# Attention with one score layout, transposed probabilities, and a new order of stages over two pairs of heads

### What is the reference?

```python
# q, k, v: (4, 8, 576, 64), f32
block_i, block_j = pos[:, None] // 64, pos[None, :] // 64
scores = np.where(block_i >= block_j, q @ k^T / 8, -1e9)
attn = exp(scores - max(scores)); attn = attn / (sum(attn) + 1e-9)
x = (attn @ v) with the 8 heads of a batch side by side   # (4, 576, 512)
# then, not touched by the change:
# u = x + real(fft(fft(x, axis=1), axis=2)); layer norm, two-layer MLP, residual;
# low-rank mixing over the sequence, a second two-layer MLP, residual
```

### What was edited?

Scores are computed once, with queries on the partitions. VectorE takes the maxima, and ScalarE takes the exponential with the maximum as bias and the row sum as a second output. TensorE transposes the probabilities into PSUM; ScalarE and VectorE copy them to SBUF. The values, 64 columns of one head, become the stationary operand, and the transposed probabilities move, in two halves of the queries (columns 0 to 319 and 320 to 575). The output is copied, transposed again on TensorE and scaled. Rounding of q and k goes from ScalarE to GpSimd, as `tensor_scalar`; the rest of k goes from GpSimd to VectorE. The loop runs over pairs, with the score work of pair i beside the transposes and values of pair i-1, in a fixed order on each engine.

```diff
+        S_BANK = ((None, 3, 6, 0, 4), (None, 2, 7, 7, 1))
+        SMALL_BANK = 4
+        T_BANK = ((0, 3, 0, 3), (1, 4, 1, 2))
+        V_BANK = (7, 6)
+        OT_BANK = (6, 5)
+
...
+        def pe_scores(pe, p, h, t, free):
+            if not exists(p):
+                return
+            wait_operands(pe, p, h)
+            for semaphore, q in free:
+                after(pe, semaphore, q)
+            o = operand(p, h)
+            a = tile_start(t)
+            parts = [(0, S // 2), (S // 2, S)] if t == NT - 1 else [(0, max(width(t), 256))]
             for i, (c, d) in enumerate(parts):
+                for q, k in ((q_pair, k_pair), (q_mask, k_mask)):
+                    m = nc.tensor.matmul(psum[S_BANK[h][t] + i][:, 0:d - c], q[:, o, a:a + P], k[:, o, c:d],
                                          start=q is q_pair, stop=q is q_mask)
...
+            nc.scalar.activation(dst, src, ACT.Exp, bias=neg_max[:, p % 2, c:c + 1], scale=1.0,
+                                 accum_out=row_sum[:, p % 2, c:c + 1]).then_inc(exp_done[h][t], 1)
...
+        def pe_transposes(pe, p, h, g, free):
+            if not exists(p):
+                return
+            for t in ((4,), (3,), (2, 1), (4, 3, 2, 1))[g]:
+                after(pe, exp_done[h][t], p)
+            if g == 1 and h:
+                after(pe, exp_small, p)
+            for semaphore, q in free:
+                after(pe, semaphore, q)
+            bank = psum[T_BANK[h][g]]
+            if g == 3:
+                for t in range(1, NT):
+                    a = prob_start(t) + P * t
+                    m = nc.tensor.transpose(bank[0:HD, P * t - P:P * t], prob[:, h, a:a + HD], ident[:, :])
+            else:
+                at = 0
+                for t in ((4,), (3,), (2, 1))[g]:
+                    for j in range(t):
+                        a = prob_start(t) + P * j
+                        m = nc.tensor.transpose(bank[:, at:at + P], prob[:, h, a:a + P], ident[:, :])
+                        at += P
+                if g == 1 and h:
+                    m = nc.tensor.transpose(bank[0:HD, at:at + P], prob[:, 0, 0:HD], ident[:, :])
+            m.then_inc(t_done[h][g], 1)
...
+        def pe_values(pe, p, half, free):
+            if not exists(p):
+                return
+            s = p % 2
+            pe.wait_ge(load_v[s], 16 * (p // 2 + 1))
+            for h in range(2):
+                for g in ((1, 2, 3), (0, 1, 3))[half]:
+                    after(pe, moved[h][g], p)
+            for semaphore, q in free:
+                after(pe, semaphore, q)
+            a, b = ((0, SPLIT_COL), (SPLIT_COL, S))[half]
+            last = (2, 4)[half]
+            for j in range(last + 1):
+                q = max(a, P * j)
+                for h in range(2):
+                    m = nc.tensor.matmul(psum[V_BANK[half]][HD * h:HD * h + HD, q - a:b - a],
+                                         v_sb[:, s, j, HD * h:HD * h + HD],
+                                         probT[:, h, PT_STEP * j + q:PT_STEP * j + b], start=j == 0, stop=j == last)
+            m.then_inc(pv_done[half], 1)
...
+        def dve_low_keys(dve, p, h):
+            if not exists(p):
+                return
+            o = operand(p, h)
+            dve.wait_ge(rounded, 2 * (2 * p + h) + 1)
+            nc.vector.scalar_tensor_tensor(k_pair[0:HD, o, :], k_raw[0:HD, h, :], SCALE,
+                                           k_pair[0:HD, o, :].bitcast(F32), ALU.mult, ALU.subtract
+                                           ).then_inc(low_keys[h], 1)
...
                     if u + 2 < UNITS:
-                        sp.wait_ge(split_done, 2 * u + 2)
+                        sp.wait_ge(low_queries, u + 1)
+                        sp.wait_ge(low_keys[u % 2], u // 2 + 1)
                         load_head(u + 2)
...
-                def split_low(u):
+                pool.wait_ge(const_done, 2)
+
+                def split(u):
                     p, h = divmod(u, 2)
-                    o = operand(u)
-                    pool.wait_ge(rounded, 2 * u + 1)
-                    if u:
-                        pool.wait_ge(split_done, 2 * u)
-                    nc.gpsimd.tensor_tensor(k_pair[0:HD, o, :], k_raw[0:HD, h, :],
-                                            k_pair[0:HD, o, :].bitcast(F32), ALU.subtract).then_inc(split_done, 1)
+                    o = operand(p, h)
+                    pool.wait_ge(load_qk[h], 64 * (p + 1))
+                    if p > 1:
+                        for t in range(1, NT):
+                            after(pool, s_done[h][t], p - 2)
+                        after(pool, s_small, p - 2)
+                    nc.gpsimd.tensor_scalar(k_pair[:, o, :], k_raw[:, h, :], SCALE, 1.0, ALU.mult, ALU.mult
+                                            ).then_inc(rounded, 1)
+                    nc.gpsimd.tensor_scalar(q_pair[:, o, :], q_raw[:, h, :], 1.0, 1.0, ALU.mult, ALU.mult
+                                            ).then_inc(rounded, 1)
                     pool.wait_ge(rounded, 2 * u + 2)
-                    pool.wait_ge(split_done, 2 * u + 1)
                     nc.gpsimd.tensor_tensor(q_pair[HD:P, o, :], q_raw[HD:P, h, :],
-                                            q_pair[HD:P, o, :].bitcast(F32), ALU.subtract).then_inc(split_done, 1)
+                                            q_pair[HD:P, o, :].bitcast(F32), ALU.subtract).then_inc(low_queries, 1)
+                    pool.wait_ge(low_queries, u + 1)
...
                 for u in range(UNITS):
-                    split_low(u)
-                    b, n = divmod(u - 12, 2 * PPB)
+                    split(u)
+                    b, n = divmod(u - FOLD_FROM, 2 * PPB)
                     if b >= 0 and n <= 2 * FOLD_PARTS:
-                        pool.wait_ge(split_done, 2 * u + 2)
                         fold(b, n)
                         pool.wait_ge(folded, FOLD_STEPS * b + 2 * n + 2)
...
+                for i in range(-1, PAIRS + 1):
+                    act_exp(act, i - 1, 0, 3)
+                    act_exp(act, i - 1, 0, 1)
+                    act_exp(act, i - 1, 1, 4)
+                    act_exp(act, i - 1, 1, 3)
+                    act_small_exp(act, i - 1)
+                    move(act, copy, i - 1, 1, 0)
+                    move(act, copy, i - 1, 0, 3)
+                    move(act, copy, i - 1, 1, 3)
+                    move(act, copy, i - 1, 1, 1)
+                    move(act, copy, i - 1, 0, 1)
+                    act_exp(act, i, 1, 2)
+                    move(act, copy, i - 1, 0, 0)
+                    act_exp(act, i, 1, 1)
+                    act_exp(act, i, 0, 2)
+                    act_exp(act, i, 0, 4)
...
+                for i in range(-1, PAIRS + 1):
+                    dve_low_keys(dve, i, 0)
+                    dve_max(dve, i, 1, 2)
+                    move(dve, copy, i - 1, 1, 2)
+                    dve_max(dve, i, 1, 1)
+                    dve_max(dve, i, 0, 2)
+                    dve_max(dve, i, 0, 4)
+                    move_out(dve, copy, i - 1, 0)
+                    dve_max(dve, i, 0, 3)
+                    dve_max(dve, i, 0, 1)
+                    dve_max(dve, i, 1, 4)
+                    dve_low_keys(dve, i + 1, 1)
+                    dve_max(dve, i, 1, 3)
+                    move_out(dve, copy, i - 1, 1)
+                    dve_recip(dve, i - 1)
+                    dve_small_max(dve, i)
+                    move(dve, copy, i, 0, 2)
+                    dve_normalize(dve, i - 1)
...
+                for i in range(-1, PAIRS + 1):
+                    pe_transposes(pe, i - 1, 1, 3, free=((exp_done[1][4], i - 1),))
+                    pe_scores(pe, i, 1, 2, free=((exp_done[1][3], i - 1),))
+                    pe_transposes(pe, i - 1, 1, 1, free=((exp_small, i - 1),))
+                    pe_transposes(pe, i - 1, 1, 2, free=((moved[1][0], i - 1),))
+                    pe_transposes(pe, i - 1, 0, 1, free=((moved[0][3], i - 1),))
+                    pe_transposes(pe, i - 1, 0, 0, free=((moved[0][2], i - 1),))
+                    pe_scores(pe, i, 1, 1, free=((moved[1][3], i - 1),))
+                    pe_scores(pe, i, 0, 4, free=((norm_done, i - 2), (moved[1][1], i - 1),))
+                    pe_scores(pe, i, 0, 2, free=((norm_done, i - 2),))
+                    pe_scores(pe, i, 0, 1, free=((moved[0][1], i - 1),))
+                    pe_values(pe, i - 1, 0, free=((exp_done[1][2], i),))
+                    pe_scores(pe, i, 0, 3, free=((moved[0][0], i - 1),))
+                    pe_scores(pe, i, 1, 4, free=((exp_done[1][1], i), (moved[1][2], i - 1),))
+                    pe_scores(pe, i, 1, 3, free=((out_done[0], i - 1),))
+                    pe_values(pe, i - 1, 1, free=((exp_done[0][2], i),))
+                    pe_small_scores(pe, i, free=((exp_done[0][4], i),))
+                    pe_transposes(pe, i, 0, 2, free=((exp_done[0][3], i),))
+                    pe_transposes(pe, i, 0, 3, free=((exp_done[0][1], i),))
```

(265 more changed lines are left out.)

207 lines of the change are left out of this document (61 added, 146 removed).

### What did one profiled run look like?

One profiled execution on the slowest core, in us unless ns is written; L12 is line 12 of the kernel. 1 busy time (PEld: TensorE's weight loads), 2 busy tenths in 40 slices (PEclk: granted clock), 3 DMA queues, 4 the chain that ended last, 5 costly groups with the idle time before them and its releaser, 6 DMA issues.

```text
span 1183.0 us, 17391 instructions
## 1 busy us (share of the span) xinstructions
PE 1162.7 (98%) x6484; PEld 1022.7 (86%) x6484; DVE 368.6 (31%) x810; ACT 471.0 (40%) x902; POOL 661.8 (56%) x565
## 2 busy tenths in 40 slices
PE   4999999999999999999999999999999999999998
PEld 3888888876689999999999899598999989999997
DVE  2555555533363232322322221432212112121211
ACT  4444444421133443443444343344443444444332
POOL 4337474724356566666567566155556656655664
PEclk9999999999999999999999999999999999999999
DMA  9757575618010000000000043100000000000000
GB/s 220 172 149 190 150 183 144 143 36 274 1 46 1 1 2 1 1 1 1 0 0 0 0 125 125 36 1 1 27 1 27 1 1 27 0 27 0 27 1 27
DMA packets 58557, 64.02 MB, mean 54 GB/s; under 512 B 25777, under 2 KB 34995, under 8 KB 58493
## 3 DMA queue, kind: packets, MB, share of 16 engines
q1 hardware_dynamic: 58392, 62.85, 19.5%
q10 hardware_dynamic: 100, 0.32, 0.1%
HBM read 44.27 MB, written 4.72 MB: 41 GB/s over the span
## 4 chain that ended last, share of the span: by engine, by line
PE 96%; SPq 1%; DMA 1%; DVE 0%; ACT 0%; POOL 0%; issue 0%; POOLq 0%
PE scores_ps L419 34%; PE scores_ps L433 23%; PE bank L433 11%; PE bank L352 9%; PE scores_ps L324 5%; PE scores_ps L254 5%; PE scores_ps L1042 3%; PE scores_ps L448 1%; PE scores_ps L557 1%; PE scores_ps L1061 1%; DMA q_raw<-qT 1%; PE bank L1061 1%; PE scores_ps L1064 1%; SPq L620 0%; DMA batch_sel<-sel_tab 0%; PE bank L557 0%
## 5 line engine op out<-in xcount | busy, mean ns | idle before, releaser
L473 POOL TENSOR_TENSOR w_lo<-w_raw,w_hi 128x512 fp32r<-128x512 f32 x192 | 248.8, 1296 | 266.5 <-ACT w_hi L469 266.5
L504 DVE SCALAR_TENSOR_TENSOR h_lo<-scores_ps,h_hi 128x384 fp32r<-128x384 f32 x192 | 107.0, 557 | 545.3 <-ACT h_hi L500 545.3
L482 POOL TENSOR_TENSOR w_lo<-w_raw,w_hi 128x512 fp32r<-128x512 f32 x192 | 247.5, 1289 | 42.5 <-ACT w_hi L478 41.2
L419 PE MATMUL scores_ps<-inT_hi,w_hi 128*128 128x384 f32 x768 | 260.6, 339 | 0.0
L419 PE MATMUL scores_ps<-inT_hi,w_lo 128*128 128x384 f32 x768 | 258.7, 337 | 0.0
L419 PE MATMUL scores_ps<-inT_lo,w_hi 128*128 128x384 f32 x768 | 257.8, 336 | 0.0
L500 ACT ACTIVATE h_hi<-scores_ps 128x384 fp32r<-128x384 f32 x192 | 94.5, 492 | 265.2 <-PE scores_ps L419 265.2
L478 ACT ACTIVATE w_hi<-w_raw 128x512 fp32r<-128x512 f32 x192 | 121.0, 630 | 155.5 <-PE bank L433 155.5
L433 PE MATMUL scores_ps<-w_hi,h_lo 128*128 128x512 f32 x384 | 152.4, 397 | 0.0
L433 PE MATMUL scores_ps<-w_lo,h_hi 128*128 128x512 f32 x384 | 151.6, 395 | 0.0
L419 PEld LDWEIGHTS scores_ps<-inT_hi,w_hi 128*128 128x128 f32 x768 | 144.3, 188 | 7.2 <-issue 0.2
(11 more groups left out here) (104 smaller groups left out, 1469.5 us busy)
## 6 DMA issues: line engine op xcount, KB each, us to landing
k_raw<-kT SPq DMA_DIRECT2D x64, 144.0 KB, 3.0
q_raw<-qT SPq DMA_DIRECT2D x64, 144.0 KB, 3.0
v_sb<-v_tiles SPq DMA_DIRECT2D x32, 160.0 KB, 3.7
k_mask<-k_pair SPq DMA_DIRECT2D x32, 144.0 KB, 2.9
q_mask<-q_pair SPq DMA_DIRECT2D x32, 144.0 KB, 3.3
w_raw<-w1a SPq DMA_DIRECT2D x16, 256.0 KB, 5.4
w_raw<-w2a SPq DMA_DIRECT2D x16, 256.0 KB, 5.9
w_raw<-w1b SPq DMA_DIRECT2D x16, 256.0 KB, 2.7
```

The lines of the kernel that those rows point to most:

```text
L419: m = nc.tensor.matmul(hid_ps[r][:, 0:CN], a[:, r, kd, :], b[:, parity, kd, :], start=kd == 0 and b is inT_hi and a is w1_hi, stop=kd == K ...
L473: nc.gpsimd.tensor_tensor(w1_lo[:, slab % 2, :, :], w1_raw[:, slab, :, :], w1_hi[:, slab % 2, :, :].bitcast(F32), ALU.subtract).then_inc(w ...
L482: nc.gpsimd.tensor_tensor(w2_lo[:, slab % 2, :], w2_raw[:, slab, :], w2_hi[:, slab % 2, :].bitcast(F32), ALU.subtract).then_inc(w2_lo_done, 1)
L504: nc.vector.scalar_tensor_tensor(h_lo[:, slab % 2, :], hid_ps[slab % 2][:, 0:CN], 0.0, h_hi[:, slab % 2, :].bitcast(F32), ALU.max, ALU.sub ...
```

### What were the times without the change?

| what | before |
|---|---|
| median of 3 runs | 1185.0 us |
| profiled execution, its own time | 1184.84 us |
| its span | 1183.0 us |
| PE busy | 1162.7 us (98%) |
| DVE, ACT, POOL busy | 368.6, 471.0, 661.8 us |
| share of PE in the chain that ended last | 96% |
| granted TensorE clock | 1.0 |

### What was expected?

The prediction took a loop through the single raw buffers to bound the kernel: 8 x 14.4 + 7 x 17.0 = 234 us against 225, plus about 5 for filling and draining, +14, shortened to +11: 1196 us, range 1155 to 1225.

### What happened to the run time?

Run time went up by 7.3%.

The change took 1271.9 us (median of 4 runs) against 1184.9 us for the kernel before, measured beside it: a ratio of 1.0735, 95% interval 1.0717 to 1.0754. That is 87 us more.

What follows compares the result with a forecast made beforehand.

Steps and rivals of the forecast that it cites:

- TensorE's work falls and stops setting the pace: TensorE in attention: one score layout dropped, 34 transposes added; 11 to 12.5 us a pair instead of 15.0.
- a loop through the single raw buffers: Attention, pair to pair: load 4.8, GpSimd 4.1, VectorE 5.0, handovers 0.5; 14.4 us an iteration.
- a fold: On GpSimd between the heads in seven iterations: two operations near 1.3 us, making the iteration 17.0 us.
- A one-operand pass of GpSimd over 576 columns: GpSimd's rounding of k by one tensor_scalar, estimated at 0.9 us from 1.42 for two operands.
- the end of VectorE's round: VectorE's work late in the iteration, ahead of the next load: about ten operations near 0.48 us, put at 5.0.
- 4.8 was put for the load: Load for head 0 of the next pair: 1.8 us from first issue to last, landing 3.0 more.
- The 5 us for filling and draining: Filling and draining two pairs in attention, claimed to add about 5 us more than in the kernel before.
- sum of +11 us: Whole kernel: +14 us from iterations, filling and draining, shortened by fewer copies at the end to +11.

### Why was the prediction wrong?

**The main cause.** The change is 87 us slower because the DMA queue's issuing engine issues strictly in the program's order, so that a copy which TensorE needs stood behind a load that was held back. In the change, the load of the next pair's q and k must wait until VectorE has formed the rest of k of the present pair, which is VectorE's first step of a round. Behind this held load stands the copy of the high halves of head 1 of the present pair, which TensorE's first scores of the same round need. The copy's data were ready 12 us before it was issued (at 87.6 us, issued at 100.06). So every round closes a loop: end of TensorE's round, normalization, rest of k, four load issues, copy, 3.0 us to land, first scores. TensorE waited for that copy 111.0 us in thirteen rounds, 7.6 to 8.0 us in most. Moving only the copy ahead of the load gave back 53.5 us (1271.9 to 1218.4 us); moving it further back cost 55 us (1326.6 us); the copy ahead and the rest of k early gave 1157.7 us, 27 us faster than the kernel before.

The Trainium skill, page "DMA: Bandwidth & Descriptors", section "Anatomy of one DMA — SWDGE (gpsimd) path", says that any wait on a semaphore happens on the issuing sequencer, before dispatch. The trace agrees, though that section is about DMAs that GpSimd issues and this queue is issued by SP: SP issued nothing from 84.2 to 96.70 us, the held load went out 0.08 us after the rest of k was done, and the copy 0.04 us after the last of the four load issues ended.

**That TensorE's work falls and stops setting the pace: right, the size a little high.** The prediction put a pair at 11 to 12.5 us of TensorE, from dropping one score layout and adding transposes. The last pair, with nothing ahead of its copies, took 10.4 us, against 15.0 before.

**That a loop through the single raw buffers sets the pace: a real loop, but not the longest one.** The prediction followed the load's data forward (load, GpSimd, VectorE) and got 14.4 us a round, 17.0 with a fold. With the copy and the values moved ahead of the load, that loop binds: 13.5 to 14.6 us a round with little or no fold work, 16.8 to 19.7 with more. The whole kernel then took 1197.2 us, against a prediction of 1196; that it agrees to 1 us is partly luck, since the terms below were off both ways. The step that failed is the path that was said to set the pace. It followed the held load only to its own consumers and put nothing for what else stands behind it on the engine that issues it. There stood the copy, a wait of 7.6 to 8.0 us for TensorE in most rounds, and behind that the values' load, which became the next wait, 5.0 us in one round read, when the copy alone was moved. The real round took 20.3 to 20.7 us in place of 14.4. Two rounds took 26.8 and 24.3 us, because nine and five copies of a finished batch stood ahead of the copy as well.

**The clock was left out.** In the round read, TensorE ran 5.0 us at a granted clock of 0.50, its lower level of 1.2 GHz, behind a standstill of 7.7 us. The stretch from a round's first scores to its values took 5.6 us behind a standstill of 7.9 us, and 3.3 us in the last pair, which came without one: 2.3 us a round. The Trainium skill, page "TensorE: Matmul & The Clock Gate", section "Part 1: The HAM clock gate", says that throttled is the default state and that activity releases it; the trace agrees. The lower clock is a consequence of the waits: with copy first and rest of k early, the mean granted clock of the run rose from 0.941 to 0.988.

The sum closes. A usual round needs 10.4 us of TensorE, waits 7.6 to 8.0, and loses 2.3 to the clock: some 20.5 us, against 15.0 before. Over the whole attention, TensorE was busy 41.4 us less than before (202.4 us after 243.8) and idle 128.6 us more (145.1 after 16.5), together the 87 us. Nearly all the added idle time stands before scores that need the copy: 111.0 us in thirteen rounds, 11.3 ahead of the second round, and 6.8 more at the start (21.3 against 14.5). The first two of these copies too were issued behind a held load, the second also behind two large table loads.

**Sizes.** A one-operand pass of GpSimd over 576 columns took 0.67 us, where 0.9 was estimated. With copy and values moved ahead, the end of VectorE's round took 5.1 us in the round read, from GpSimd's rounding of k to the end of the next rest of k, where 5.0 plus 0.5 was estimated; from that rest of k to GpSimd's start it took 5.1 us, where 4.8 was put for the load. The 5 us for filling and draining came from no row; at the start alone the two longer waits are 18.1 us (11.3 + 6.8). But for that, which is the queue again, these errors are small beside the missing wait. The prediction's sum of +11 us was +87 because of the queue, not because of a price.

**What stays open.** With copy, values and rest of k all moved, the kernel took 1161.8 us, and 1157.7 without moving the values. As ratios to the kernel before these are 0.980 and 0.978, with intervals that overlap, so no difference is shown, and no gain. VectorE's waits for GpSimd and TensorE's for VectorE are visible there (26.0 and 31.8 us); how folds and loads share in it was not tried apart.

### What carries over to other kernels?

In these runs a wait on the queue's issuing engine held everything that the program had put behind it, also a copy whose data had been ready for 12 us. When a change gives a load a new condition, list what stands behind that load on the same engine, and who needs it when. A pair of stages that should overlap can be chained again in this way, and the trace shows it as TensorE waiting for a DMA whose source was ready many microseconds before its issue.

### What did the runs show of the hardware?

VectorE and GpSimd got in each other's way on operands in SBUF. In the run with the copy first, VectorE's rest of k, two SBUF inputs, took 1.50 us beside GpSimd's rest of q, and 0.74 us where GpSimd stood still. GpSimd, which had begun first, took its usual 1.41 us. Where VectorE's operation had begun first, at 123.25 us, GpSimd's took 1.79 us (timelines of VectorE and GpSimd):

```profile
88.87 1.50 DVE L460 SCALAR_TENSOR_TENSOR k_pair<-k_raw,k_pair 64x576 fp32r<-64x576 f32 x1
...
93.84 0.74 DVE L460 SCALAR_TENSOR_TENSOR k_pair<-k_raw,k_pair 64x576 fp32r<-64x576 f32 x1
...
88.35 1.41 POOL L800 TENSOR_TENSOR q_pair<-q_raw,q_pair 64x576 fp32r<-64x576 f32 x1
...
123.71 1.79 POOL L800 TENSOR_TENSOR q_pair<-q_raw,q_pair 64x576 fp32r<-64x576 f32 x1
```

The Trainium skill, page "SBUF — State Buffer", section "Who interferes with whom", says that a VectorE instruction with two SBUF inputs contends with a GpSimd instruction that reads SBUF. The rows agree. Next to nothing of the 87 us rests on it: in the changed kernel the rest of k of head 0, which lets the load out, took 0.74 us in every round but the first and the last.
